# Peeled expert chosen one tile earlier, its weights split in pieces of 512, and the routing table built after the token gather

## What was changed

The choice of the star moves up: its first step from tile 7, c = 1 to tile 6, c = 4, and the rest into tiles 7 and 8. SyncE waits for the choice at the start of its round 7 instead of 8, and the loads of the first MLP weights move from its rounds 6 and 7 to 9 and 10. GpSimd gathers the first peeled block before it splits any weights, and splits in pieces of 512 columns, each one waited for. The turn and split of the first peeled block move from tile 11 to tile 10. VectorE computes the factors before it splits the second block, and the table after the token numbers. TensorE's token matmuls and the turn of the second block's h lie inside the first down product, which goes to bank 7; ScalarE waits for the end of that product before it copies the second half of h.

```diff
@@ SyncE
+                if n == TB + 1:
+                    sp.wait_ge(star_ready, 1)
+                    load_star(sp.value_load(star_table[0:1, 0:1], min_val=0, max_val=E - 1))
-                if n in (6, 7):
-                    load_step(None, n - 6, n - 6)
+                if n in (9, 10):
+                    load_step(None, n - 9, n - 9)
-                if n == 8:
-                    sp.wait_ge(star_ready, 1)
-                    load_star(sp.value_load(star_table[0:1, 0:1], min_val=0, max_val=E - 1))
@@ GpSimd
             def split_star_w1(kk):
                 pool.wait_ge(w1_loaded[kk // 2], 16)
-                pool.tensor_copy(w1_hi[:, kk, :], w1_land[:, kk, :]).then_inc(w1_hi_ready, 1)
-                pool.wait_ge(w1_hi_ready, kk + 1)
-                pool.tensor_tensor(w1_lo[:, kk, :], w1_land[:, kk, :], w1_hi[:, kk, :].bitcast(F32), ALU.subtract)\
-                    .then_inc(w1_split, 1)
+                for half in range(2):
+                    cols = slice(half * 512, half * 512 + 512)
+                    step(pool.tensor_copy(w1_hi[:, kk, cols], w1_land[:, kk, cols]))
+                    step(pool.tensor_tensor(w1_lo[:, kk, cols], w1_land[:, kk, cols], w1_hi[:, kk, cols].bitcast(F32), ALU.subtract))
+                pool.sem_inc(w1_hi_ready, 1)
+                pool.sem_inc(w1_split, 1)
...
-            for kk in range(KD):
-                split_star_w1(kk)
...
             gather_star(0)
-            for kk in range(KF // 4):
-                split_star_w2(kk)
+            for kk in range(KD // 2):
+                split_star_w1(kk)
             pool.wait_ge(xcur_ready, 1)
             gather_star(1)
-            for kk in range(KF // 4, KF // 2):
+            for kk in range(KD // 2, KD):
+                split_star_w1(kk)
+            for kk in range(KF // 2):
                 split_star_w2(kk)
@@ ScalarE
+            act.wait_ge(h_turned, 2)
+            for half in range(2):
+                if half:
+                    act.wait_ge(y_made, 1)
+                copy(h_hi[:, 4 * half:4 * half + 4, :], bank[3 + half][:, :].rearrange("p (k c) -> p k c", c=P)).then_inc(h_hi_ready, 1)
             act.wait_ge(table_ready, 1)
...
-            split_h(1)
-            split_gv(0, 32)
             split_x(2)
             with act.If(next_kth > 0):
                 split_w1(next_kth)
+            split_gv(0, 32)
@@ TensorE
-                    if c == 2 and n == TB + 1:
+                    if c == 1 and n == TB + 1:
                         count_star()
-                    if c == 2 and n == TB + 3:
+                    if c == 2 and n == TB + 2:
                         place_star()
-                    if c == 2 and last == 2:
+                    if c == 2 and last == 1:
                         turn_star_x()
...
-            down(0, 0)
+            down(0, 0, range(0, 4), 7)
             tokens()
+            down(0, 0, range(4, 6), 7)
             turn_h(1)
+            down(0, 0, range(6, KF), 7)
             down(1, 0, range(0, KF // 2))
             pe.wait_ge(table_ready, 1)
@@ VectorE
-                if (n, c) == (TB + 1, 1):
+                if (n, c) == (TB, 4):
                     first_best(0).then_inc(star_onehot, 1)
-                if (n, c) == (TB + 1, 3):
+                if (n, c) == (TB + 1, 2):
                     dve.wait_ge(star_counted, 1)
...
-                if (n, c) == (TB + 3, 3):
+                if (n, c) == (TB + 2, 3):
                     dve.wait_ge(star_placed, 1)
...
-                    if last == 2 and c == 3:
+                    if last == 1 and c == 4:
                         split_x(0, b=3)
...
             for n in range(5, NT - 2):
                 tile(n, n % 2, 8 * (n - n % 2))
+                if n == TB + 2:
+                    x_star_copy(0)
             tile(NT - 2, 0, 8 * (NT - 2), last=1)
-            x_star_copy(0)
+            x_star_copy(1)
             tile(NT - 1, 1, 8 * (NT - 2), last=2)
-            x_star_copy(1)
...
-            split_x(1)
             dve.wait_ge(f_zeroed, 16)
...
             dve.reciprocal(factor[:, :, :], bc(fsum[:, 3, :], XW - DM)).then_inc(factor_ready, 1)
+            split_x(1)
...
+            step(dve.tensor_reduce(table_f[:, T_KTH:T_KTH + NSLOT], le_used[:, :, :], AX.X, ALU.add),
+                 dve.tensor_scalar(table_f[:, T_EXP:T_EXP + E], table_f[:, T_EXP:T_EXP + E], -1.0, 0.0, ALU.add, ALU.max))
...
+            dve.tensor_copy(table[:, 0:T_NB + 1], table_f[:, 0:T_NB + 1]).then_inc(table_ready, 1)
+            split_h(1, (1,))
...
-            y_copy(0)
-            split_h(1)
+            y_copy(0, 7)
...
-            split_gv(0, 0)
             x_cur_copy(2)
             split_x(2)
             with dve.If(next_kth > 0):
                 split_w1(next_kth)
+            split_gv(0, 0)
```

More of the change, by code:

```diff
@@ L671, in split_star_w1 @@
                 pool.wait_ge(w1_loaded[kk // 2], 16)
-                pool.tensor_copy(w1_hi[:, kk, :], w1_land[:, kk, :]).then_inc(w1_hi_ready, 1)
-                pool.wait_ge(w1_hi_ready, kk + 1)
-                pool.tensor_tensor(w1_lo[:, kk, :], w1_land[:, kk, :], w1_hi[:, kk, :].bitcast(F32), ALU.subtract)\
-                    .then_inc(w1_split, 1)
+                for half in range(2):
[4 more added lines that the diff above has]
+                pool.sem_inc(w1_split, 1)
             def split_star_w2(kk):
-                rows = slice(2 * kk, 2 * kk + 2)
                 pool.wait_ge(w2_loaded, 16)
[L681 to L684, removed]
-            for kk in range(KD):
-                split_star_w1(kk)
+                for row in (2 * kk, 2 * kk + 1):
+                    step(pool.tensor_copy(w2_hi[:, 0, row, :], w2_land[:, row, :]))
+                    step(pool.tensor_tensor(w2_lo[:, 0, row, :], w2_land[:, row, :], w2_hi[:, 0, row, :].bitcast(F32), ALU.subtract))
+                pool.sem_inc(w2_hi_ready, 1)
+                pool.sem_inc(w2_split, 1)
             for i in range(2):
@@ L795, in tile @@
                 for c in range(1, 5):
-                    if c == 3 and last == 2:
+                    if c == 3 and last == 1:
                         split_star_x()
@@ L1140, in tile @@
                             pe.wait_ge(star_read, 1)
-                        if n == TB + 3:
+                        if n == TB + 2:
                             pe.wait_ge(star_read, 2)
@@ L1197, in turn_h, with down @@
                 last.then_inc(h_turned, 1)
-            def down(i, kth, chunks=range(KF)):
+            def down(i, kth, chunks=range(KF), b=5):
                 for kk in chunks:
@@ L1206, in down @@
                     lo = w2_lo[:, bass.ds(kth % 2, 1), kk, :]
-                    pe.matmul(bank[5][:, :], h_hi[:, kk, :], hi, start=(kk == 0), stop=False)
-                    pe.matmul(bank[5][:, :], h_hi[:, kk, :], lo, start=False, stop=False)
-                    last = pe.matmul(bank[5][:, :], h_lo[:, kk, :], hi, start=False, stop=(kk == KF - 1))
+                    pe.matmul(bank[b][:, :], h_hi[:, kk, :], hi, start=(kk == 0), stop=False)
+                    pe.matmul(bank[b][:, :], h_hi[:, kk, :], lo, start=False, stop=False)
+                    last = pe.matmul(bank[b][:, :], h_lo[:, kk, :], hi, start=False, stop=(kk == KF - 1))
                     if kk == KF - 1:
@@ L1222, in tokens @@
                 for t in range(NT):
-                    last = pe.matmul(bank[7][:, 0:2 * NSLOT], lane_hot[:, t, :], block_val[:, t, :, :].rearrange("p a b -> p (a b)"),
+                    last = pe.matmul(bank[6][:, P:P + 2 * NSLOT], lane_hot[:, t, :], block_val[:, t, :, :].rearrange("p a b -> p (a b)"),
                                      start=(t == 0), stop=(t == NT - 1))
@@ L1470, in peel @@
                     step(dve.tensor_tensor(star_eq[:, :], star_eq[:, :], iota_me8[:, :], ALU.mult))
-                if (n, c) == (TB + 1, 4):
                     step(dve.tensor_reduce(star_first[:, :], star_eq[:, :], AX.X, ALU.min))
@@ L1475, in peel @@
                     dve.tensor_copy(star_table[:, :], star_f[:, :]).then_inc(star_ready, 1)
-                if (n, c) == (TB + 2, 1):
+                if (n, c) == (TB + 1, 3):
                     step(dve.tensor_tensor(star_oh, onehot[:, own, :], bc_mid(star[:, :], TB), ALU.mult),
@@ L1481, in peel @@
                          dve.tensor_tensor(r_eq[:, own, :], star_cnt[:, own, :], star_oh, ALU.mult))
-                if (n, c) == (TB + 2, 2):
                     step(dve.tensor_reduce(star_rank[:, :], r_eq[:, own, :], AX.X, ALU.add))
@@ L1485, in peel @@
                                                   op0=ALU.mult, op1=ALU.add))
-                if n == TB + 2 and c in (3, 4):
-                    i = c - 3
+                if (n, c) in ((TB + 1, 4), (TB + 2, 1)):
+                    i = n - TB - 1
                     dve.scalar_tensor_tensor(out=star_hot[:, :, i, :], in0=bc(star_pos[:, :], P), scalar=FAR_RANK - i * P,
```

(69 more changed lines are left out.)

## The program it belongs to

```python
def _moe_ref(x, w_gate, w_output_gate, w1, w2):      # x: 1536 x 512, 8 experts, F = 1024
    logits = x @ w_gate
    e_idx = np.argmax(logits, axis=1)
    probs = np.exp(logits - logits.max(-1, keepdims=True))
    probs /= probs.sum(-1, keepdims=True) + 1e-09
    gate_w = probs[np.arange(N), e_idx]
    eom = 1.0 / (1.0 + np.exp(-(x @ w_output_gate)))
    for e in range(E):
        mask = e_idx == e
        h = np.maximum(x[mask] @ w1[e], 0.0)
        out[mask] = gate_w[mask, None] * eom[mask, e, None] * (h @ w2[e])

def _moe2_ref(x, w_gate, w_val, w_out):              # 1536 tokens, d_ff = 1536
    return (1.0 / (1.0 + np.exp(-(x @ w_gate))) * (x @ w_val)) @ w_out
```

## The kernel as it stood

| | |
|---|---|
| median of 3 runs | 611.39 us (609.54 to 611.55) |
| the profiled execution | 609.7 us, span 608.1 us |
| TensorE matmul busy | 580.0 us, 95% of the span |
| VectorE busy | 304.4 us, 50% |
| ScalarE busy | 245.0 us, 40% |
| GpSimd busy | 97.5 us, 16% |

### Its profile

The page is one execution under the profiler, slowest core; times in us unless marked ns, Lnnn a source line. Parts: engine busy times, 40 slices in busy tenths (PEclk is TensorE's granted clock), DMA queues, the critical chain, the costliest instruction groups (busy, mean ns, idle before and its releaser), DMA issues.

```text
span 608.1 us, 9679 instructions
## 1 busy us (share of the span) xinstructions
PE 580.0 (95%) x3060; PEld 493.9 (81%) x3061; DVE 304.4 (50%) x719; ACT 245.0 (40%) x546; POOL 97.5 (16%) x142
## 2 busy tenths in 40 slices
PE   5898999889799999999999999999999999999995
PEld 4798899788678888888888888888888888888884
DVE  7566678867746326432364343544344544333431
ACT  4666666522254226222333333443333434333321
POOL 5530500981211111111000000002000002000002
PEclk9999999889999999999999999999999999999998
DMA  9795337411564511351143333235333235333201
GB/s 258 170 253 148 86 113 259 163 58 8 166 217 168 194 36 52 104 194 48 36 138 105 103 104 91 67 102 174 104 105 86 86 88 169 108 103 93 80 1 70
DMA packets 100175, 71.54 MB, mean 118 GB/s; under 512 B 36144, under 2 KB 85296, under 8 KB 100144
## 3 DMA queue, kind: packets, MB, share of 16 engines
q1 hardware_dynamic: 96880, 60.59, 33.8%
q0 software_dynamic: 3264, 10.56, 5.1%
HBM read 61.31 MB, written 9.82 MB: 117 GB/s over the span
## 4 chain that ended last, share of the span: by engine, by line
PE 85%; DVE 8%; ACT 3%; issue 1%; DMA 1%; POOL 0%; POOLq 0%; SPq 0%; DVEq 0%; ACTq 0%
PE bank L1291 11%; PE bank L1293 11%; PE bank L1292 11%; PE bank L1302 5%; PE bank L1304 5%; PE bank L1303 5%; PE bank L1001 4%; PE bank L1207 4%; PE bank L1209 3%; PE bank L1208 3%; PE bank L1186 3%; PE bank L1188 3%; PE bank L1187 3%; PE bank L1009 2%; PE bank L1195 1%; PE bank L1036 1%
## 5 line engine op out<-in xcount | busy, mean ns | idle before, releaser
L1729 DVE TENSOR_TENSOR hid<-bank,sig 128x512 f32<-128x512 f32 x36 | 24.9, 692 | 137.9 <-PE bank L1293 137.9
L762 ACT ACTIVATE probs<-probs,neg_max 128x184 f32<-128x184 f32 x96 | 42.2, 440 | 39.4 <-DVE neg_max L1414 39.0
L723 POOL DMA_INDIRECT out_dram<-o_sb,out_idx x12 | 11.7, 976 | 287.0 <-ACT o_sb L729 284.2
L1291 PE MATMUL bank<-x_hi,w_hi_g 128*128 128x512 f32 x144 | 56.6, 393 | 0.0
L1293 PE MATMUL bank<-x_hi,w_lo_g 128*128 128x512 f32 x144 | 56.1, 390 | 0.0
L1304 PE MATMUL bank<-w_hi_o,hid_lo 128*128 128x512 f32 x144 | 56.1, 390 | 0.0
L1291 PE MATMUL bank<-x_hi,w_hi_v 128*128 128x512 f32 x144 | 56.1, 390 | 0.0
L1292 PE MATMUL bank<-x_lo,w_hi_g 128*128 128x512 f32 x144 | 56.1, 390 | 0.0
L1292 PE MATMUL bank<-x_lo,w_hi_v 128*128 128x512 f32 x144 | 56.1, 390 | 0.0
L1302 PE MATMUL bank<-w_hi_o,hid_hi 128*128 128x512 f32 x144 | 56.1, 390 | 0.0
L1303 PE MATMUL bank<-w_lo_o,hid_hi 128*128 128x512 f32 x144 | 56.1, 390 | 0.0
(11 more groups left out here) (259 smaller groups left out, 1224.7 us busy)
## 6 DMA issues: line engine op xcount, KB each, us to landing
stage_g<-in_moe_w_gate_dram SPq DMA_DIRECT2D x36, 256.0 KB, 3.1
stage_v<-in_moe_w_val_dram SPq DMA_DIRECT2D x36, 256.0 KB, 3.6
stage_o<-in_moe_w_out_dram SPq DMA_DIRECT2D x36, 256.0 KB, 2.6
w_raw<-in_moe_w_dram SPq DMA_DIRECT2D x4, 1024.0 KB, 6.1
w_raw<-in_moe_w_dram SPq DMA_DIRECT2D x2, 2048.0 KB, 11.5
y_tokens<-y_cur POOLq DMA_DIRECT2D x13, 256.0 KB, 2.3
q_in<-in_q_dram SPq DMA_DIRECT2D x12, 256.0 KB, 3.1
k_raw<-in_k_dram SPq DMA_DIRECT2D x16, 192.0 KB, 3.6
```

Source lines behind the costliest of these rows:

```text
L1291: pe.matmul(bank[w][:, :], w_hi[u][w][:, cols], x2_hi[:, tg, kk, :], start=(kk == 0), stop=False)
```

## Timing with the edit

New time over old: 1.0204, so slower.

| | before | changed kernel |
|---|---|---|
| median | 611.39 us (609.54 to 613.57, 5 runs) | 621.84 us (621.15 to 625.34, 5 runs) |
| ratio to before | | 1.0204, 95% interval 1.018 to 1.0228 |
| profiled execution, span | 609.7 us, 608.1 us | 625.34 us, 623.7 us |

The change made the kernel slower by 2.0%. The profiled execution of the changed kernel is the slowest of its five. Its x_tile of tile 3 already comes 3.2 us later than before (62.94 against 59.74 us) and that of tile 4 4.9 us later (73.54 against 68.69), in a stretch whose instructions the change leaves alone and in which the granted clock was lower (0.96 in the first 85 us, before 1.00). The rest is 15.6 - 4.9 = 10.7 us, close to the 10.5 us between the medians.

A forecast was written before the change was run, and what follows sets the result against it. The prediction took a loop of TensorE and VectorE to bound the kernel around the change. Its terms, 3.4 + 1.5 + 1.5 - 0.6 = 5.8 us, led from 611.4 to 605.6 us, range 601.8 to 609.8.

The forecast's parts named there:

- 0.6 us: Right after tile 8: a loss of about 0.6 us, from consuming the star gather while 4 MB land and from tile 8's extra steps.
- way to slower: At the early x_star copy: VectorE waits some 8 us for a gather behind the weight loads, about 614 us; chance slower 0.07.
- Holds, 3.4 us: In the tiles: VectorE's small steps held by GpSimd instructions; two holds go away, the third shrinks, winning 3.4 us.
- GpSimd ends its splits well before the down products need them: Star weight splits: despite more GpSimd instructions, they end well before the down products need them; no size given.
- Clock, 1.5 us back: TensorE's long gaps: the lower clock level over 30 us costs 2.7 us, of which 1.5 us is counted back.
- After the tiles, 1.5 us: After the tiles: tokens inside the down product and h split in halves win 1.5 us of two waits totalling 3.4 us.

## Looking back

### Why the prediction was wrong

**The main cause.** The prediction was 605.6 us, faster; measured were 621.84 us. The largest single cause, 1.3 of the 2.0 points, is that a 24 KB store of zero factors was left behind the 4 MB of star weights in SyncE's order. The star's gather waits for it, and left at 115.4 us although its indices were ready at 108.0; VectorE, which now needs the gathered rows right behind tile 8, waited 7.5 us and TensorE 6.7 us. With the store alone moved ahead of the weights, the kernel took 615.59 us (ratio 1.0077 instead of 1.0204); with VectorE's copy of the gathered rows alone moved one tile later, 616.30 us (1.0095). The late gather costs in two ways: VectorE stands in front of it, and GpSimd's splits, which stand behind it in GpSimd's order, end at 152.1 us instead of 136.4, in the middle of the routing steps.

**The step that failed.** It was the term "0.6 us" for the star gather, consumed right after tile 8 while 4 MB land. VectorE waited 7.5 us there, and tile 9 became 6.3 us longer. The prediction had this very mechanism as its way to slower, VectorE waiting some 8 us for a gather behind the weight loads, at about 614 us, and gave it 7%. It had the size of the wait about right, but not what hangs on it: the late splits and the lower clock behind the tiles, and so 621.84 instead of 614 us. Its estimate of 0.6 us left out the other thing that the gather waits for: the weights' load moved above the zero store in SyncE's program, and GpSimd's wait for that store (f_zeroed) stood unchanged in front of the gather. Where the store was put first, the gather still took 7.2 us to use instead of 3.65 and VectorE waited 3.0 us, so 0.6 us was too small even without the queue.

**Holds, 3.4 us.** This was the gain counted for small VectorE steps that are held until a GpSimd instruction ends. The mechanism was right. In the changed kernel the two peel steps of 1.85 and 1.37 us, now in tile 8 where GpSimd is idle, took 0.17 and 0.20 us, though the row sum's small step still took 0.80 us in tile 9 and 1.10 in tile 11. With the small pieces alone, the three steps of 1.85, 1.37 and 1.52 us took 0.41, 0.54 and 0.88 us, and tile 10's x_tile came 5.0 us earlier. What failed is the step that made them a gain: they returned as other waits. That kernel took 613.57 us, ratio 1.0068, because GpSimd needed 4.26 us instead of 3.43 per 1,024 columns, its gather left 4.2 us later, VectorE and TensorE waited 3.7 us for it, and the last splits held the ranking's steps, from 0.21 to as much as 1.27 us.

**GpSimd ends its splits well before the down products need them.** In the changed kernel they end at 152.1 us, 8.3 us before the first down product at 160.44. This is true and beside the point. The first to suffer from late splits is VectorE's ranking, right behind the tiles, and through ScalarE's order TensorE's turn of h (1.9 us of waiting in the changed kernel, 2.3 us with the small pieces alone). The prediction asked only who needs GpSimd's results, not whom its work blocks.

**Clock, 1.5 us back.** The forecast counted on fewer long gaps of TensorE and so on a higher clock. It went the other way: 0.89 granted in 100 to 130 us instead of 0.91, and 0.83 in 150 to 180 us instead of 1.00. TensorE's new 6.7 us gap and its 4.0 us wait for x_cur were each followed by matmuls at the lower level (1.2 GHz), behind the latter in steps of 0.43 instead of 0.23 us. Over the whole execution 0.978 to 0.981 was granted in the five runs of the changed kernel, and 0.986 to 0.996 in twenty runs of the kernel before. With 0.981 against 0.991 this is about 6 us of the 10.5 (an estimate, and an upper one, since TensorE was not the limit all the time).

**After the tiles, 1.5 us.** This was the gain counted for the token matmuls inside the down product and the split of h in halves. The 1.6 us wait for h_lo did go, but the wait for x_cur grew from 1.8 to 4.0 us, since the table is complete only behind half of the split of h and VectorE's further steps. With the old order after the tiles the changed kernel took 619.48 us (ratio 1.0136), with waits of 2.0 and 1.7 us. The gain was zero at best.

**What stays open.** With the store put first the kernel is still 0.8% slower than before. With the old order after the tiles as well it is 0.6% slower, and with whole pieces besides 0.7%; these three cannot be told apart. In all three VectorE waits 3.0 to 3.5 us for a gather that was issued while the weights were landing, and in two of them GpSimd holds steps of the ranking. But one profiled execution of each, cut at the x_tile of tile 5 and at that of tile 11, puts most of what is left elsewhere (us; the last column is the granted clock in 85 to 200 us):

| kernel | to tile 5 | tiles 6 to 11 | behind | clock |
|---|---|---|---|---|
| before | 79.3 | 55.0 | 473.8 | 0.97 |
| changed | 84.1 | 57.7 | 481.9 | 0.93 |
| changed, copy of the gathered rows a tile later | 80.5 | 50.2 | 484.3 | 0.94 |
| changed, old order after the tiles | 81.7 | 58.9 | 478.2 | 0.94 |
| changed, store first | 81.7 | 55.4 | 477.9 | 0.96 |
| store first, old order after the tiles | 80.0 | 53.4 | 477.0 | 0.99 |
| the same with whole pieces | 81.1 | 55.6 | 475.3 | 0.97 |
| before, with small pieces | 79.4 | 53.4 | 479.5 | 0.94 |

Tiles 6 to 11 take as long as before, or less, in most of these kernels, and every one is slower behind the tiles, by 1.5 to 10.5 us. Work that shifted against the last x_tile, TensorE's waits and the clock can each have a part in that; the runs do not separate them. The first column is the same work in all eight and differs by up to 4.8 us from execution to execution, so differences of 2 us in this table decide nothing. The early gather used a tile later, together with the early zero store, was not tried.

### What to carry to other kernels

When a large load moves up in an engine's program, look at each small DMA that it passes, and at who waits for that: here 24 KB behind 4 MB cost 6.3 us (621.84 against 615.59), more than the 5.8 us that the whole change was to win. When work is given to GpSimd or moved on it, price both what waits for its result and which small VectorE steps will run beside it; and where a first wait shrinks, find the next one in the same engine's order before the gain is booked: with the copy of the gathered rows a tile later, tiles 6 to 11 took 4.8 us less than before the change, and what follows them 10.5 us more. A consumer placed in the order of the engine that paces the loop needs its data with room to spare, as one late gather stops everything behind it.

### What the runs showed of the hardware

- A DMA issue can be long. Behind 4 MB of loads SyncE's issue of a 24 KB store took 5.57 us instead of 0.43 us. With that store moved ahead of the loads, the 256 KB store of x_tile that came next in their wake took 5.43 us to issue, and the one after it 0.34 us.
- The same gather of 128 rows took 3.65 us from issue to use after the 4 MB of weights had landed, and 7.2 us when it was issued while they were landing.
- Behind TensorE's 4.0 us wait for x_cur twelve matmuls of 512 columns ran at the lower clock, in steps of about 0.43 us. Behind the 1.8 us wait at the same place before, the granted clock stayed at 1.00 and the steps were 0.23 us.
- Halving GpSimd's pieces halves the cast (1.04 to 0.61 us) and the subtraction (2.36 to 1.27 us) only nearly, and the waits between them add more: 4.26 us instead of 3.43 for the same 1,024 columns.
